# Routing search beside the experts: the digit of a five-bit round found on VectorE, with eleven TensorE visits in place of sixteen

**Profile.** One profiled execution on the slowest core, in us unless ns is written; L12 is line 12 of the kernel. 1 busy time (PEld: TensorE's weight loads), 2 busy tenths in 40 slices (PEclk: granted clock), 3 DMA queues, 4 the chain that ended last, 5 costly groups with the idle time before them and its releaser, 6 DMA issues.

```text
span 814.8 us, 17724 instructions
## 1 busy us (share of the span) xinstructions
PE 778.6 (96%) x5989; PEld 743.1 (91%) x5989; DVE 457.1 (56%) x1136; ACT 465.3 (57%) x980; POOL 530.0 (65%) x500
## 2 busy tenths in 40 slices
PE   7999996399999999999999999999999999999995
PEld 6888885299999999999999999999999999999995
DVE  6999997785774585358535853675364622330001
ACT  5777766052784287337733773477347635853653
POOL 8888882576875288528852885288537854954652
PEclk9999998589999999999999999999999999999998
DMA  6877792220230040004000500040014004000000
GB/s 184 232 215 209 199 333 106 94 100 2 78 108 11 21 166 20 21 10 165 21 30 1 171 16 30 8 169 10 30 29 147 11 31 157 28 1 31 1 1 29
DMA packets 33739, 65.68 MB, mean 81 GB/s; under 512 B 4560, under 2 KB 20944, under 8 KB 33280
## 3 DMA queue, kind: packets, MB, share of 16 engines
q1 hardware_dynamic: 27072, 50.36, 19.2%
q0 software_dynamic: 3136, 9.64, 3.7%
q10 hardware_dynamic: 3456, 4.72, 1.6%
HBM read 55.26 MB, written 9.44 MB: 79 GB/s over the span
## 4 chain that ended last, share of the span: by engine, by line
PE 93%; DVE 3%; issue 1%; POOL 1%; ACT 1%; DMA 0%; SPq 0%; DVEq 0%; ACTq 0%; POOLq 0%
PE o_ps L1477 8%; PE o_ps L1479 8%; PE o_ps L1478 8%; PE m_ps L1457 6%; PE m_ps L1461 6%; PE m_ps L1465 6%; PE o_ps L1417 4%; PE m_ps L1399 3%; PE a_ps L640 3%; PE m_ps L1397 3%; PE o_ps L1419 3%; PE o_ps L1418 3%; PE m_ps L1400 3%; PE y_ps L607 3%; PE xr_ps L583 3%; PE y_ps L597 2%
## 5 line engine op out<-in xcount | busy, mean ns | idle before, releaser
L1094 POOL TENSOR_TENSOR t_lo<-whole,t_hi 128x384 fp32r<-128x384 f32 x190 | 212.3, 1119 | 86.0 <-ACT t_hi L1183 84.2
L1126 POOL TENSOR_TENSOR whole<-whole,below 128x384 f32<-128x384 f32 x126 | 136.8, 1085 | 130.3 <-ACT below L1202 129.4
L1477 PE MATMUL o_ps<-w_out_hi,t_hi 128*128 128x384 f32 x378 | 127.7, 338 | 0.3 <-POOL t_lo L1094 0.2
L1479 PE MATMUL o_ps<-w_out_hi,t_lo 128*128 128x384 f32 x378 | 126.6, 335 | 0.0
L1478 PE MATMUL o_ps<-w_out_low,t_hi 128*128 128x384 f32 x378 | 126.4, 334 | 0.0
L1457 PE MATMUL m_ps<-y_hi,w_in_hi 128*128 128x384 f32 x288 | 99.7, 346 | 0.0
L1461 PE MATMUL m_ps<-y_hi,w_in_low 128*128 128x384 f32 x288 | 96.6, 335 | 0.0
L1198 ACT ACTIVATE whole<-m_ps 128x384 f32<-128x384 f32 x96 | 47.0, 489 | 65.4 <-PE m_ps L1465 63.2
L1202 ACT ACTIVATE below<-below 128x384 f32<-128x384 f32 x128 | 67.3, 526 | 16.8 <-ACT below L1199 0.8
L1182 ACT ACTIVATE whole<-m_ps 128x384 f32<-128x384 f32 x48 | 23.6, 491 | 93.0 <-PE m_ps L1397 83.3
L1477 PEld LDWEIGHTS o_ps<-w_out_hi,t_hi 128*128 128x128 f32 x378 | 70.9, 188 | 1.3 <-issue 0.9
(11 more groups left out here) (278 smaller groups left out, 1881.5 us busy)
## 6 DMA issues: line engine op xcount, KB each, us to landing
w_raw<-w SPq DMA_DIRECT2D x16, 1536.0 KB, 6.4
f_in<-f_t SPq DMA_DIRECT2D x48, 96.0 KB, 2.4
k_in<-k_t SPq DMA_DIRECT2D x48, 96.0 KB, 2.6
q_in<-q_t SPq DMA_DIRECT2D x48, 96.0 KB, 2.5
v_in<-v_rows SPq DMA_DIRECT2D x24, 192.0 KB, 2.9
x_scratch<-x_row ACTq DMA_DIRECT2D x24, 192.0 KB, 2.6
w_in_raw<-w_in SPq DMA_DIRECT2D x1, 3072.0 KB, 11.1
w_out_raw<-w_out SPq DMA_DIRECT2D x1, 3072.0 KB, 21.3
```

Of the source, the lines that this page charges most:

```text
L1094: nc.gpsimd.tensor_tensor(t_lo[n % RING][:], whole[n % 3][:], t_hi[n % RING][:], ALU.subtract).then_inc(lo_made, 1)
L1126: nc.gpsimd.tensor_tensor(tile[:], tile[:], below[m % 2][:], ALU.subtract).then_inc(g_made, 1)
L1477: nc.tensor.matmul(o_ps[t][:], hi[:, rows], w_out_hi[:, m, :], start=(m == 0), stop=False)
L1479: ins = nc.tensor.matmul(o_ps[t][:], lo[:, rows], w_out_hi[:, m, :], start=False, stop=(m == MI - 1))
```

**Old kernel.**

| what | value |
|---|---|
| time, median of three | 816.87 us (816.64 to 816.91) |
| span of the profiled execution | 814.8 us |
| TensorE matmul busy | 778.6 us (96%) |
| VectorE / ScalarE / GpSimd busy | 457.1 / 465.3 / 530.0 us |
| granted TensorE clock, mean | 0.978 |
| from 320 to 405 us: TensorE / VectorE busy | 85.00 / 48.98 us, clock 1.00 |
| chain that ended last | PE 93%, DVE 3% |

**Task.**

```python
logits = x @ w_gate                       # x: 3072 x 384, 8 experts
order = np.argsort(-logits.flatten())
for idx in order:                         # best pairs first
    tok, e = (int(idx) // E, int(idx) % E)
    if assigned[tok] >= 0 or counts[e] >= cap:   # cap = 3072 / 8 = 384
        continue
    assigned[tok] = e
    counts[e] += 1
for e in range(E):
    out[assigned == e] = np.maximum(x[assigned == e] @ w1[e], 0.0) @ w2[e]
h = out @ w_in                            # 384 -> 2048
g = np.where(h > 0.0, h, np.exp(np.minimum(h, 0.0)) - 1.0)
return g @ w_out
```

**Change tried.** In the five-bit rounds of all searches but the first, the marks of the limits are no longer added up by a TensorE product. VectorE takes the maximum of the marks over the experts (32 partitions, one value each), transposes this column, broadcast to 32x32, into the four quarters of 128 partitions, and sums each row. Such a round then has one visit, and a search beside an expert eleven instead of sixteen; the places of the visits, their numbering and the counting of marks follow. The 7-bit round keeps its product.

```diff
-    VISITS, MARKS = 2 * ROUNDS + 4, 3 * ROUNDS + 4
+    VISITS, MARKS = ROUNDS + 5, 2 * ROUNDS + 5
...
+    def visit_of(r, n, rounds):
+
+        if is_first(r):
+            return (n // 2, n % 2) if n < 2 * rounds else (rounds, n - 2 * rounds)
+        if rounds and n < 2:
+            return 0, n
+        if rounds and n <= rounds:
+            return n - 1, 0
+        return rounds, n - rounds - (1 if rounds else 0)
+
+    def marks_before(r, i):
+
+        return 3 * i if is_first(r) else 2 * i + 1 if i else 0
...
             elif start:
-                visits = {("h", 3): 0, ("y", 1): 1, ("y", 2): 2, ("h", 6): 3, ("h", 7): 4, ("y", 4): 5, ("y_end", 0): 6, ("y_end", 2): 7,
-                          ("g01", 0): 8, ("g", 2): 9, ("g", 4): 10, ("o", 0): 11, ("g", 6): 12, ("g", 7): 13, ("g", 8): 14, ("g", 9): 15}
+                visits = {("h", 3): 0, ("y", 1): 1, ("y", 2): 2, ("h", 7): 3, ("y_end", 0): 4,
+                          ("g01", 0): 5, ("g", 4): 6, ("g", 6): 7, ("g", 7): 8, ("g", 8): 9, ("g", 9): 10}
             else:
-                visits = {("h", 0): 0, ("o", MI - 2): 1, ("h", 2): 2, ("h", 3): 3, ("h", 4): 4, ("y", 1): 5, ("y", 2): 6, ("h", 6): 7,
-                          ("h", 7): 8, ("y", 4): 9, ("y_end", 0): 10, ("y_end", 2): 11, ("g01", 0): 12, ("g", 3): 13, ("o", 0): 14, ("o", 2): 15}
+                visits = {("h", 0): 0, ("o", MI - 2): 1, ("h", 2): 2, ("h", 4): 3, ("y", 2): 4,
+                          ("h", 7): 5, ("y_end", 0): 6, ("g01", 0): 7, ("g", 3): 8, ("o", 0): 9, ("o", 2): 10}
...
-                        v.tensor_tensor(reached_by[5][0:wide], reach_quad[0:wide, 0:experts], room_left[0:wide], ALU.is_ge).then_inc(hit_ready, 1)
+                        then(v.tensor_tensor(room_left[:], reach_quad[0:QUARTER, 0:experts], room_left[:], ALU.is_ge))
+                        then(v.tensor_reduce(any_reached[:], room_left[:], AX.X, ALU.max))
+                        for part in range(4):
+                            ins = v.transpose(reached_rows[part * QUARTER:(part + 1) * QUARTER], any_reached[:].to_broadcast([QUARTER, QUARTER]))
+                        then(ins)
+                        with nc.allow_low_precision(reason="a sum of ones and zeros"):
+                            then(v.tensor_reduce(digit[:], reached_rows[:, 0:wide], AX.X, ALU.add))
                     else:
                         v.tensor_tensor(reached_by[DIGITS[i]][0:wide], reach_ps[0:wide], rem[0:wide], ALU.is_ge).then_inc(hit_ready, 1)
-                    seen()
-                    then(v.tensor_reduce(digit[:], digit_ps, AX.X, ALU.max))
+                        seen()
+                        then(v.tensor_reduce(digit[:], digit_ps, AX.X, ALU.max))
```

More of the change, by code:

```diff
@@ L901, in route_and_feed @@
         room_left = sb("room_left", [QUARTER, experts])
+        any_reached = sb("any_reached", [QUARTER, 1])
+        reached_rows = sb("reached_rows", [P, QUARTER])
         ids_even = sb("ids_even", [HALF, 2 * TT])
@@ L1292, in visit @@
                 rounds = 0 if last else ROUNDS
-                at = n - 2 * rounds
-                if at < 0:
-                    i = n // 2
+                i, at = visit_of(r, n, rounds)
+                marks = marks_before(r, i)
+                if i < rounds:
                     ways = ways_of(i)
-                    if n % 2 == 0:
+                    if at == 0:
                         middle = EARLY if is_first(r) and n == 0 else tiles // 2
@@ L1300, in visit @@
                             if half == 0 and not is_first(r):
-                                pe.wait_ge(hit_ready, marks_till(r, 3 * i + 2))
+                                pe.wait_ge(hit_ready, marks_till(r, marks + 2))
                             else:
-                                pe.wait_ge(hit_ready, marks_till(r, 3 * i + 1 + half))
+                                pe.wait_ge(hit_ready, marks_till(r, marks + 1 + half))
                             pe.sem_inc(pe_turn, 1)
@@ L1312, in visit @@
                     else:
-                        pe.wait_ge(hit_ready, marks_till(r, 3 * i + 3))
+                        pe.wait_ge(hit_ready, marks_till(r, marks + 3))
                         pe.sem_inc(pe_turn, 1)
@@ L1317, in visit @@
                 else:
-                    pe.wait_ge(hit_ready, marks_till(r, 3 * rounds + at + 1))
+                    pe.wait_ge(hit_ready, marks_till(r, marks + at + 1))
                     pe.sem_inc(pe_turn, 1)
@@ L1329, in visit @@
                             if t and t % (tiles // LIST_PARTS) == 0:
-                                pe.wait_ge(hit_ready, marks_till(r, 3 * rounds + 4 + t // (tiles // LIST_PARTS)))
+                                pe.wait_ge(hit_ready, marks_till(r, marks + 4 + t // (tiles // LIST_PARTS)))
                                 pe.sem_inc(pe_turn, 1)
@@ L1606, in search @@
                 rounds = 0 if last else ROUNDS
+                marks = marks_before(r, rounds)
                 def seen():
@@ L1688, in search @@
                     mark_ties()
-                dve.wait_ge(hit_ready, marks_till(r, 3 * rounds + 2))
+                dve.wait_ge(hit_ready, marks_till(r, marks + 2))
                 v.scalar_tensor_tensor(out=sure[:], in0=first[:], scalar=turn_max[:, 0:1], in1=over_line[:, 1], op0=ALU.is_equal, op1=ALU.mult)
@@ L1711, in search @@
                     list_members()
-                dve.wait_ge(hit_ready, marks_till(r, 3 * rounds + 3))
+                dve.wait_ge(hit_ready, marks_till(r, marks + 3))
                 then(v.tensor_tensor(absent[:], absent[:], listed[:], ALU.add))
```

**Predicted.** The prediction took TensorE as the bound: 816.9 us, less 4.0 us for 30 removed products, plus 5.1 us of new waits in six experts, gives 818.0 us. It forecast 817.9 us, range 815.0 to 819.9.

**After the run.** Run time went up by 0.72%.

The changed kernel takes 822.54 us (822.37 to 822.63) against 816.75 us before in the same session: ratio 1.0072, 95% interval 1.0059 to 1.0084. That is 5.8 us slower; 817.9 us was forecast, 1.0 us above the 816.87 us measured before.

What follows compares the result with a forecast made beforehand.

Steps and rivals of the forecast that it cites:

- TensorE is the bound, and each wait is paid: From 320 to 405 us TensorE is busy for all 85 us, so every wait it gains lengthens the span.
- The place of the new wait: Last search round: y_lo subtractions now follow digit, line and held_over, so TensorE waits before the y_lo products in six experts.
- The size of the wait: Before the y_lo products: about 0.8 to 0.9 us in each of six experts, 5.1 us; 0.75 us for VectorE's added operations.
- The value of a product: Five-bit rounds on TensorE: one digit product costs about 0.135 us, so the 30 removed give back 4.0 us.
- The rate that I named for small operations: On VectorE, small operations start 0.2 us apart when chained; the 0.75 us estimate was drawn from this.

**Why the prediction was wrong.**

**What happened.** The change made the kernel 5.8 us slower. The main cause is a new wait of TensorE in six experts, about 1.0 us each and 6.2 to 6.3 us together: VectorE now finds the digit itself and ends the search's last round, up to `held_over` (the marks of the tokens above the new limit), before it makes `y_lo`, and TensorE waits for `y_lo`. With the visits of five experts placed some 1 us earlier, so that y_lo came in time, the kernel took 817.17 us in place of 822.54. The second cause is 2.7 us from the places of the buffers: the kernel before, with the two new tensors allocated and never used, took 819.16 us against 816.47. In the two traces the waits add 6.3 us, the o steps 2.9 us, and all the rest, with the removed products in it, gives back 3.9 us; another 0.4 us lies outside the profiled span. 6.3 + 2.9 - 3.9 + 0.4 = 5.7, and 5.8 was measured. The steps of the prediction that failed are thus two: the sum had no term for the places of the buffers, and its term for the wait was too small.

**TensorE is the bound, and each wait is paid: right.** The changed kernel with its buffers where they were before, measured once as it is and once with the visits of five experts earlier, took 819.80 us with six waits and 814.45 us with one: 5.35 us for five waits that measure 1.02 to 1.03 us each in the trace.

**The place of the new wait: right.** I had named the three y_lo subtractions behind held_over, in each of six experts, and there it is: TensorE idle 5.2 us, six times, in front of the products that read y_lo, and nowhere else that it was not before.

**The size of the wait: too small.** I took 0.75 us for the maximum, the transposes and the sum, and a wait of 0.8 to 0.9 us. Reach to the start of the sum took 441.95 - 440.70 = 1.25 us in place of the 0.97 I had put. Each of the four transposes lasts about 202 ns, their starts lie some 215 ns apart, and the four take 0.85 us: they do not overlap, and I had counted them as if they did. The rate that I named for small operations, one start every 0.2 us, would have given 1.2 us from reach to the sum, close to what was measured; 0.75 us for six operations did not follow from it. The wait came out as 1.02 us per expert (1.12 in the first) and 6.2 us in all, where I had 5.1. The Trainium skill, "VectorE: DVE Perf Modes", section "The TRN2 errata — SBUF-src ops pay a fixed extra latency per instruction", says that operations with sources in SBUF pay an extra cost per instruction that does not depend on size. The rows of the kernel before agree that most of a small operation does not go by its size: one on a single element per partition takes 153 ns, one on 24 elements 182 ns. How much of the 202 ns of a transpose is such a cost no run here shows.

**The value of a product: right in the trace.** I had 0.135 us each, 4.0 us in all, from one gap of starts. Outside the o steps and the waits, the four kernels without the products (the changed one, with visits earlier, with buffers unmoved, and with both) run 3.6 to 4.2 us shorter in their traces, 0.12 to 0.14 us per product. But the whole time gains less: with the wait nearly gone and the buffers in their old places the change brought 2.0 us and still held one wait of 1.1 to 1.3 us, 3.1 to 3.3 us in all. The missing 0.7 us lies outside the profiled span, where that kernel spends 2.65 us against 1.96 before. The prediction had nothing for this, and its cause is open.

**The missing term.** The sum had no line for the two new tensors. They lie ahead of the experts' weights, `w_out_hi` and the buffers of y and t, and push them 160 bytes on. In the o steps, which the change does not touch, the median matmul then takes 337 ns in place of 334, and the starts inside those steps spread by 2.9 us in all. Taking the tensors to the end of the allocation gave 2.7 us back (819.80 us), with the waits unchanged. The Trainium skill, "SBUF — State Buffer", section "Operand start alignment", says that an operand must start at a multiple of its element size, and adds "This is about legality, not speed". The shift of 160 bytes keeps to that rule, and the same program still took 2.7 us longer. Without this term the time would have stayed in my range, but only just: the changed kernel with unmoved buffers took 819.80 us, and the range ended at 819.9.

**What stays open.** A shift of 32 bytes changed nothing (ratio 1.0000), one of 64 bytes cost about 0.9 us, one of 160 bytes 2.7 us. Whether an address is a multiple of 64 is thus not the rule. I did not find which operand's place counts, nor what takes the 0.4 to 0.7 us more outside the span. And no run tells apart how much of the wait is the new order on VectorE and how much the longer chain.

**What to carry to other kernels.**

When a small product is moved from the bound engine to a helper, look at what else the helper makes for the bound engine behind it in its order: here about 4 us were saved on TensorE and 6 lost, because `y_lo` stood behind the lengthened chain on VectorE (`held_over` began at 443.14, `y_lo` at 443.61, too late for TensorE, which could have started on it at 444.2). The deadline was met again by moving the start of the chain, without touching the work.

It is worth allocating new scratch tensors behind the large operands, or running the kernel before once with them unused: here 0.3% was the place of the buffers and not the edit. Only with both put right did the idea show a gain, 0.26% (0.16 to 0.35%).

**What the runs showed of the hardware.**

- The place of the buffers in SBUF changes the spacing of back-to-back fp32 matmuls. The mean distance of starts in the o steps was 175.2 ns, 175.6 (32 bytes further), 177.5 (64) and 177.9 (160), and the same program took 816.5, 816.7, 817.4 and 819.2 us.
- A 32x32 fp32 transpose on VectorE takes about 202 ns, four of them on end 0.85 us; a maximum over 32x8 takes 149 ns.
- A product of 128x8 between large matmuls costs TensorE 0.12 to 0.14 us of its trace, though its row shows 0.18 us of busy time.
- The time outside the profiled span is not the same for every kernel: 1.9 to 2.0 us in the four with the products, 2.35 to 2.7 us in the four without. Why is open.
